# Dense products in plain float32 in place of three products of split halves

**Profile.** One profiled execution on the slowest core, in us unless ns is written; L12 is line 12 of the kernel. 1 busy time (PEld: TensorE's weight loads), 2 busy tenths in 40 slices (PEclk: granted clock), 3 DMA queues, 4 the chain that ended last, 5 costly groups with the idle time before them and its releaser, 6 DMA issues.

```text
span 864.5 us, 21584 instructions
## 1 busy us (share of the span) xinstructions
PE 848.3 (98%) x9400; PEld 821.1 (95%) x9400; DVE 526.6 (61%) x1099; ACT 325.4 (38%) x569; POOL 276.7 (32%) x290
## 2 busy tenths in 40 slices
PE   6999999999999999999999999999999999999997
PEld 5889999999999999999999999999999999999997
DVE  6785829456347437518607507659777857767762
ACT  3453313223123213213303312255465746555732
POOL 2452424424315315404604402320242324233301
PEclk9999999999999999999999999999999999999999
DMA  6941212203103102202201000193576748666720
GB/s 236 367 141 46 67 47 75 85 11 102 48 10 108 51 1 84 84 1 76 74 20 39 2 1 29 34 418 142 193 280 261 306 189 313 245 264 241 311 88 23
DMA packets 24576, 110.53 MB, mean 128 GB/s; under 512 B 3528, under 2 KB 12380, under 8 KB 19618
## 3 DMA queue, kind: packets, MB, share of 16 engines
q1 hardware_dynamic: 20370, 98.12, 31.3%
q0 software_dynamic: 3968, 10.84, 3.3%
q10 hardware_dynamic: 144, 0.20, 0.1%
HBM read 99.69 MB, written 10.83 MB: 128 GB/s over the span
## 4 chain that ended last, share of the span: by engine, by line
PE 83%; DVE 1%; issue 0%; POOL 0%; ACT 0%; POOLq 0%
PE bank L539 29%; PE bank L579 15%; PE bank L1363 15%; PE bank L1320 12%; PE bank L1339 3%; PE bank L423 2%; PE bank L471 1%; PE bank L466 1%; PE bank L1300 1%; PE bank L431 1%; PE bank L452 1%; PE bank L1348 1%; PE bank L489 1%; PE bank L1286 0%; PE bank L1269 0%
## 5 line engine op out<-in xcount | busy, mean ns | idle before, releaser
L539 PE MATMUL bank<-xnt_hi,wgv_hi 128*128 128x384 f32 (+1 forms) x648 | 212.5, 328 | 0.6 <-DVE xnt_lo L774 0.3
L539 PE MATMUL bank<-xnt_hi,wgv_lo 128*128 128x384 f32 (+1 forms) x648 | 206.4, 319 | 0.0
L539 PE MATMUL bank<-xnt_lo,wgv_hi 128*128 128x384 f32 (+1 forms) x648 | 206.2, 318 | 0.0
L948 POOL TENSOR_TENSOR hid_lo<-h,hid_hi 128x384 fp32r<-128x384 f32 (+1 forms) x108 | 104.2, 969 | 284.0 <-ACT hid_hi L662 284.0
L855 DVE TENSOR_TENSOR sig<-bank,sig 128x384 f32<-128x384 f32 (+1 forms) x108 | 54.7, 506 | 168.5 <-ACT sig L666 166.3
L539 PEld LDWEIGHTS bank<-xnt_hi,wgv_hi 128*128 128x128 f32 x648 | 123.0, 190 | 4.2 <-issue 1.2
L539 PEld LDWEIGHTS bank<-xnt_lo,wgv_hi 128*128 128x128 f32 x648 | 123.3, 190 | 0.0
L539 PEld LDWEIGHTS bank<-xnt_hi,wgv_lo 128*128 128x128 f32 x648 | 123.1, 190 | 0.0
L1724 POOL DMA_INDIRECT out<-ey,row_token x31 | 41.8, 1348 | 206.9 <-DVE ey L1644 195.0
L666 ACT ACTIVATE sig<-bank 128x384 f32<-128x384 f32 (+1 forms) x108 | 49.2, 456 | 154.4 <-PE bank L539 154.4
L579 PE MATMUL bank<-wo_hi,hid_hi 128*128 128x400 f32 x288 | 99.8, 346 | 0.4 <-POOL hid_lo L948 0.3
(11 more groups left out here) (210 smaller groups left out, 1568.2 us busy)
## 6 DMA issues: line engine op xcount, KB each, us to landing
w_raw<-w SPq DMA_DIRECT2D x38, 1536.0 KB, 9.7
unit<-qka SPq DMA_DIRECT2D x22, 768.0 KB, 4.3
x_rows<-y SPq DMA_DIRECT2D x24, 192.5 KB, 2.7
vals<-v SPq DMA_DIRECT2D x24, 192.0 KB, 2.4
turned_too<-wo_turned SPq DMA_DIRECT2D x3, 576.0 KB, 10.6
landing<-wg SPq DMA_DIRECT2D x2, 768.0 KB, 10.8
landing<-wv SPq DMA_DIRECT2D x2, 768.0 KB, 11.8
land_d<-wo SPq DMA_DIRECT2D x2, 576.0 KB, 6.4
```

The lines of the kernel that those rows point to most:

```text
L539: mm = pe.matmul(gv_bank(k)[w][:, cols], wp[:, w, k, kc, :], xp[:, h, kc, cols], start=(kc == 0 and n == 0), stop=(kc == KC - 1 and n == 2))
L948: pool.tensor_tensor(hidden(hid_lo, i)[:, k, cols], h32[:, k % 2, cols], hidden(hid_hi, i)[:, k, cols].bitcast(F32), ALU.subtract)\
```

**Timings so far.**

| what | before |
|---|---|
| time, median of 3 | 868.52 us (866.85 to 869.28) |
| profiled execution: its own time, its span | 866.32 us, 864.5 us |
| TensorE matmul busy | 848.3 us (98%), 9400 instructions |
| VectorE, ScalarE, GpSimd busy | 526.6 (61%), 325.4 (38%), 276.7 us (32%) |
| chain that ended last | TensorE 83% of the span; L539 29%, L579 15%, L1363 15%, L1320 12%, L1339 3% |
| granted TensorE clock, whole run | 0.995 |

**Task.**

```python
def reference(q, k, v, alpha, moe_w_gate, moe_w_val, moe_w_out, moe_rms_g, moe2_w_gate, moe2_w_output_gate, moe2_w1, moe2_w2):
    # q, k, v, alpha: 4 x 8 x 768 x 48
    for t in range(768):
        state = alpha[:, :, t, :, None] * state + einsum('bhd,bhe->bhde', k[:, :, t], v[:, :, t])
        y[:, :, t] = einsum('bhd,bhde->bhe', q[:, :, t], state)
    x = y.transpose(0, 2, 1, 3).reshape(3072, 384)
    xn = x / sqrt(mean(x * x, -1) + 1e-6) * moe_rms_g
    g = xn @ moe_w_gate                                    # 384 x 1536
    x = (g * sigmoid(g) * (xn @ moe_w_val)) @ moe_w_out    # 1536 x 384
    logits = x @ moe2_w_gate                               # 8 experts
    e_idx = argmax(logits, axis=1)
    gate_w = softmax(logits)[arange(3072), e_idx]
    eom = sigmoid(x @ moe2_w_output_gate)
    for e in range(8):
        mask = e_idx == e
        h = maximum(x[mask] @ moe2_w1[e], 0)               # 384 x 1024
        out[mask] = gate_w[mask, None] * eom[mask, e, None] * (h @ moe2_w2[e])
```

**Change tried.** Every dense product is one plain float32 product, with no high and low parts and none of the instructions that made them. The dense weights go by DMA straight to the buffers from which TensorE reads them; before, they landed in staging buffers. Expert weights are read from the ring into which they are loaded. The narrow slots use the form of the wide ones, with 128 moving columns, and their hidden rows are not transposed. The attention stages of the next step are spread over later chunks, the last transposition coming after the first tile's projection.

```diff
-        def passes(w_hi, w_lo, x_hi, x_lo):
-            return (w_hi, x_hi), (w_hi, x_lo), (w_lo, x_hi)
...
                     if first and k % PIECE == 0:
-                        pe.wait_ge(piece_lo, 2 * (k // PIECE) + w + 1)
+                        pe.wait_ge(piece_in[2 * (k // PIECE) + w], 16)
                     for kc in range(KC):
-                        for n, (wp, xp) in enumerate(passes(wgv_hi, wgv_lo, xnt_hi, xnt_lo)):
-                            mm = pe.matmul(gv_bank(k)[w][:, cols], wp[:, w, k, kc, :], xp[:, h, kc, cols],
-                                           start=(kc == 0 and n == 0), stop=(kc == KC - 1 and n == 2))
+                        mm = pe.matmul(gv_bank(k)[w][:, cols], wgv[:, w, k, kc, :], xnt[:, h, kc, cols],
+                                       start=(kc == 0), stop=(kc == KC - 1))
...
-                    for n, (hp, wp) in enumerate(passes(hidden(hid_hi, i), hidden(hid_lo, i), wo_hi, wo_lo)):
-                        mm = pe.matmul(to[:, 0:WIDE], hp[:, k, P * t:P * t + P], wp[:, k, :],
-                                       start=(k == 0 and n == 0), stop=(k == FC - 1 and n == 2))
+                    mm = pe.matmul(to[:, 0:WIDE], hid[:, k, P * t:P * t + P], wo_sb[:, k, :],
+                                   start=(k == 0), stop=(k == FC - 1))
                 mm.then_inc(y1_ready, 1)
...
             for t in range(SIZES[i]):
                 project(t)
+                if t == 0:
+                    for (b, c), _ in STAGES[i].get(AFTER, ()):
+                        pe_turn_x(pe, b, c)
...
-                dve.tensor_tensor(h32[:, k % 2, cols], gv_bank(k)[1][:, cols], sig[:, k % 2, cols], ALU.mult)\
+                dve.tensor_tensor(hid[:, k, cols], gv_bank(k)[1][:, cols], sig[:, k % 2, cols], ALU.mult)\
                    .then_inc(h_ready, 1)
...
-                pool.wait_ge(hid_hi_ready, FC * i + k + 1)
-                pool.tensor_tensor(hidden(hid_lo, i)[:, k, cols], h32[:, k % 2, cols], hidden(hid_hi, i)[:, k, cols].bitcast(F32),
-                                   ALU.subtract)\
-                    .then_inc(hid_ready, 1)
...
-                def hidden_wide(s):
-                    pe.wait_ge(rows_hi, s + 1)
+                def hidden(s):
+                    n = P * tiles_of(s)
+                    pe.wait_ge(rt_copied, s + 1)
+                    pe.wait_ge(w1_in[s % RAW], 16 * (s // RAW + 1))
...
+                        for k in range(KC):
+                            mm = pe.matmul(eh_b[f // 2][:, at:at + n], w1_ring[:, s % RAW, f, k, :], rows_t[:, k, 0:n],
+                                           start=(k == 0), stop=(k == KC - 1))
...
-                def hidden_narrow(s):
...
-                                mm = pe.matmul(eh_b[half][:, :], xp[:, k, 0:P], wp[:, f, k, :],
-                                               start=(k == 0 and n == 0), stop=(k == KC - 1 and n == 2))
...
-                def turn_hidden(s):
...
-                        for n, (hp, wp) in enumerate(passes(eh_hi, eh_lo, w2_hi[:, s % 2], w2_lo[:, s % RAW])):
-                            mm = pe.matmul(ey_b[o % 2][:, 0:DM], hp[:, s % 2, k, P * t:P * t + P], wp[:, k, :],
-                                           start=(k == 0 and n == 0), stop=(k == EC - 1 and n == 2))
+                        mm = pe.matmul(ey_b[o % 2][:, 0:DM], eh[:, s % 2, k, P * t:P * t + P], w2_ring[:, s % RAW, k, :],
+                                       start=(k == 0), stop=(k == EC - 1))
```

More of the change, by code:

```diff
@@ L245, in shared @@
             return made
[L248 to L259, removed]
+        FREE_ROWS = 3 * STEP_T * DM + 4 * STEP_N + WIDE
+        (wgv, _, zeros, turned_too, kept), (w1_ring, w2_ring) = shared(
+            [("wgv", [P, 2, FC, KC, P], F32), ("wgv_rest", [P, RAW * (EC * KC * P + EC * DM) - 2 * FC * KC * P - FREE_ROWS], F32),
+             ("zeros", [P, WIDE], F32), ("turned_too", [P, 3, STEP_T, DM], F32), ("kept", [P, 4, STEP_N], F32)],
+            [("w1_ring", [P, RAW, EC, KC, P], F32), ("w2_ring", [P, RAW, EC, DM], F32)])
+        xnt = sb("xnt", [P, 2, KC, STEP_N])
+        sig = sb("sig", [P, 2, STEP_N])
+        second_masked = sb("second_masked", [P, 2, PAIRS, P])
         attention, routing = shared(
@@ L277, in build @@
         (unit, vals, khat, qhat, whole, inv_whole, kt, masked, state, sprime, xn, rms_sb, wr_sb) = attention
-        (rows, is_row, rows_t_hi, rows_t_lo, tiles_in, tiles_cum, rank, first_col, pos, prow, nth, col, start, pos_i, row_i,
+        (rows, is_row, rows_t, tiles_in, tiles_cum, rank, first_col, pos, prow, nth, col, start, pos_i, row_i,
          full_i, full_pairs, full_cum, taken, taken_at, so_far, first_end, first_e) = routing
[L282 to L291, removed]
+        (wo_sb, hid), expert = shared(
+            [("wo_sb", [P, FC, WIDE], F32), ("hid", [P, FC, STEP_N], F32)],
+            [("eh", [P, 2, EC, SLOT], F32), ("ey", [P, EY_RING, DM], F32), ("in_col", [P, UNITS, COLS_LEFT], F32R),
              ("pairs_end", [P, SLOTS, EXPERTS], F32), ("singles_end", [P, SLOTS, EXPERTS], F32),
@@ L371, in build @@
         SCORES, VALUES, TURN = range(3)
+        AFTER = FC
         def stages(i):
             if i == 0:
-                at = ((2, 4, 6), (7, 9, 11))
+                at = ((2, 4, 6), (7, 10, AFTER))
             elif SIZES[i + 1] == 2:
-                at = ((1, 3, 5), (7, 9, 11))
+                at = ((1, 4, 7), (7, 10, AFTER))
             elif SIZES[i] == 2:
-                at = ((0, 1, 3), (4, 5, 7), (8, 9, 11))
+                at = ((0, 2, 4), (4, 6, 8), (8, 11, AFTER))
             else:
-                at = ((1, 2, 3), (5, 6, 7), (9, 10, 11))
-            return {k: (units_ahead(i)[n], stage) for n, ks in enumerate(at) for stage, k in enumerate(ks)}
+                at = ((1, 3, 5), (5, 7, 9), (9, 11, AFTER))
+            found = {}
+            for n, ks in enumerate(at):
+                for stage, k in enumerate(ks):
+                    found.setdefault(k, []).append((units_ahead(i)[n], stage))
+            return found
         STAGES = [stages(i) for i in range(STEPS - 1)] + [{}]
-        ROUTER_AT = {4: (0, 1), 5: (2, 3)}
+        ROUTER_AT = {5: (0, 1), 6: (2, 3)}
         FOLD_AT = 8
[L388 to L391, removed]
         def put_off(i, b, c):
@@ L572, in project @@
                         if first:
-                            pe.wait_ge(router_lo, 1)
+                            pe.wait_ge(router_out, 1)
                     if first and t == 0 and k % OUT_PIECE == 0:
-                        pe.wait_ge(piece_lo, GV_PIECES + k // OUT_PIECE + 1)
-                    if t == 0 and k in (0, FC - 2, FC - 1):
-                        pe.wait_ge(hid_ready, FC * i + max(k + 1, FC - 2))
-                    for n, (hp, wp) in enumerate(passes(hidden(hid_hi, i), hidden(hid_lo, i), wo_hi, wo_lo)):
-                        mm = pe.matmul(to[:, 0:WIDE], hp[:, k, P * t:P * t + P], wp[:, k, :],
-                                       start=(k == 0 and n == 0), stop=(k == FC - 1 and n == 2))
+                        pe.wait_ge(piece_in[GV_PIECES + k // OUT_PIECE], 16)
+                    if t == 0 and k == FC - 1:
+                        pe.wait_ge(h_ready, FC * i + FC)
+                    mm = pe.matmul(to[:, 0:WIDE], hid[:, k, P * t:P * t + P], wo_sb[:, k, :],
+                                   start=(k == 0), stop=(k == FC - 1))
                 mm.then_inc(y1_ready, 1)
@@ L608, in act_squares, with act_x @@
                 .then_inc(ss_ready, 1)
-        def act_xhi(act, b, c, of=xt_b):
+        def act_x(act, b, c, of=xt_b):
             act.wait_ge(xt_ready, un(b, c) + 1)
             parity, t = place_in_step(b, c)
[L614 to L622, removed]
+            act.activation(xnt[:, parity, :, P * t:P * t + P],
+                           of[:, 0:DM].rearrange("p (k t) -> p k t", k=KC), ACT.Copy).then_inc(xnt_ready, 1)
         def act_router(act, n):
@@ L632, in act_router_out @@
             act.wait_ge(router_in_place, 1)
[L633 to L640, removed]
+            act.activation(wo_sb[:, :, DM:], router_rows_b[:, 0:FC * 2 * EXPERTS].rearrange("p (f e) -> p f e", f=FC),
+                           ACT.Copy).then_inc(router_out, 1)
         def act_gates(act, i):
@@ L666, in act_step @@
                 act.activation(sig[:, k % 2, cols], gv_bank(k)[0][:, cols], ACT.Sigmoid).then_inc(sig_ready, 1)
-                if k:
-                    upper(k - 1)
                 if k == 1 and not first:
                     act_gates(act, i - 1)
-                if first and k == ROUTER_SPLIT_AT:
-                    act_router_hi(act)
-                if first and k in PIECE_AT:
-                    act_piece(act, PIECE_AT[k])
-                if k in STAGES[i]:
-                    (b, c), stage = STAGES[i][k]
+                for (b, c), stage in STAGES[i].get(k, ()):
                     if stage == SCORES:
@@ L681, in act_step @@
                     else:
-                        act_xhi(act, b, c)
```

(208 more changed lines are left out.)

157 lines of the change are left out of this document (14 added, 143 removed).

**Predicted.** TensorE, busy in 98% of the span, was taken to bound the kernel. Terms of +106, +50, +47 and +1 made +204 us, with perhaps 4 us back at the start: 1070 us predicted, range 1040 to 1100.

**After the run.** Slower: a run takes 17.7% more time than it did.

The changed kernel took 1022.71 us (median of 4 runs, 1020.48 to 1023.17) against 868.43 us for the kernel before (866.85 to 869.28), a ratio of 1.1774 with a 95% interval of 1.175 to 1.1798. That is 154 us more. The profiled execution has a span of 1020.7 us, the one before 864.5 us.

The account below looks back on a forecast made before the run.

Parts of the forecast that it names:

- Main cause: Dense products on TensorE: plain float32 costs 0.676 us against 0.52 at 384 columns; terms +106, +50 and +47 us.
- the records would come in twos: TensorE trace: each plain float32 call is two matmuls, as four warm-up calls were recorded as eight.
- The rival: Dense products: two instructions at the split form's pace, each saving a third, about 640 us; faster was given 2%.
- the pace of plain float32: TensorE matmul starts: 0.225 us for 256 columns, 0.88 ns a column, twice for each product.
- the cleaner pace: TensorE matmul starts: 0.217 us, from the group of two warm-up calls, would make the total about 30 us less.
- The four-thirds rule: Dense products: a pace of 0.234 us, four thirds of the split form, would add about 25 us.
- What goes elsewhere: Halving and subtracting on ScalarE, VectorE and GpSimd: off the path except at the start, perhaps 4 us back.
- Narrow slots: Seven narrow slots: about 30 us of 512-column instructions become 38 us of 128-column products, 56 transposes dropped: +1 us.
- one of the worries of the prediction: 128-column products: being held up by their weight loads could add 20 us.

**Why the prediction was right in its way and wrong in its size.**

**Main cause, forecast rightly.** TensorE bounds this kernel (98% busy before and after), and a plain float32 product costs it more than the three float32r products which it replaces: at 384 columns two halves of 0.322 us, 0.644 us, against three instructions of 0.173, 0.520 us. The count in the code falls to a third, the time on the engine grows by 24%. With nothing but this form changed in the old kernel, all splits still made, it took 1028.4 us against 868.4. With only the form put back in the changed kernel it took 887.9 against 1022.7. The full change moved 868.4 to 1022.7 us.

**That the records would come in twos, forecast rightly.** The warm-up calls of the kernel before were plain float32 and stood twice in the trace; the changed kernel has 1296 records for 648 gate and value products. The rival, that the doubling was an artefact of the warm-up and the kernel would take about 640 us, fell with that count.

**The step that failed: the pace of plain float32, 0.225 us for 256 columns, 0.88 ns a column.** A half measured 0.216 us for 256 columns, 0.322 for 384 and 0.336 for 400: 0.84 ns a column. The prediction took the middle of two groups of warm-up calls in the trace of before. The group of four calls gave 0.230 as a mean; seen in narrow windows its second instruction starts at 12.74 us, 0.32 after the first, and from there each is 0.21 to 0.22 after the last:

```profile
12.42 0.48 PE L1226 MATMUL bank<-con 128*128 128x256 f32 x1
...
12.74 0.59 PE L1226 MATMUL bank<-con 128*128 128x256 f32 x2
...
12.96 0.59 PE L1226 MATMUL bank<-con 128*128 128x256 f32 x2
...
13.18 0.59 PE L1226 MATMUL bank<-con 128*128 128x256 f32 x2
```

One late start at the switch from other work had been averaged over the seven distances of a short group, and the mean had a part in the pace charged to some 3,000 instructions. The group of two calls, 0.217, was the clean one. At 384 columns a product then costs 0.124 us more than before where 0.156 was forecast, at 256 columns 0.080 where 0.099 was, at 400 columns 0.125 where 0.164 was. Over 680, 504 and 288 products these are 22, 10 and 11 us: 43 us of the 47 by which 1070 missed 1023. Two of the 43 are not the pace of plain float32: the split form at 400 columns was taken at 0.54 us and measured 0.547.

**The range.** The prediction itself worked out that the cleaner pace, 0.217 us, would take 30 us off, which is 1040, and set the low end of the range there, at the answer of one bound with nothing below it. A range whose end is the answer of a bound that was read from a row is too narrow on that side.

**The four-thirds rule was not a floor.** Four passes against three suggests a ratio of 1.33, and the prediction priced it as its upper case. The measured ratio is 1.24 at 384 columns, because the three are dearer than they look: float32r is 7% slower than bfloat16 (0.174 us for 384 columns on an idle core, where bfloat16 takes 0.163), and a quarter of a plain product is not (0.161). The 25 us of that upper case hold for four thirds of each width's own price; a pace of 0.234 us for 256 columns, kept to at every width, would be 36 us.

**What goes elsewhere, forecast as worth 4 us at the start, where TensorE was to wait for the first split pieces.** The size came near, but that wait is hardly in the trace. TensorE waits 10.4 us in all before and 10.3 us after; before, at most 0.2 us of it are for the low parts of the gate and value weights and 0.5 us for those of the output weights. The first gate and value product starts 0.7 us sooner (26.85 to 26.14 us): TensorE had waited 1.9 us for the low part of the normalised rows, and waits 1.1 us for the rows themselves. Another 1.7 us, an estimate, are TensorE's clock: in the profiled execution of the kernel before, the mean granted clock is 0.63 from 26 to 30 us and 0.95 from 30 to 34, which is 3.4 us at 1.2 GHz in place of 2.4; after the change it is 1.00 in both. TensorE had been busy in 5.1 of the ten us from 16 to 26 in both kernels, so why it fell in one of them is open. Taking away every split and the narrow form's transposes in the plain form was worth 5.7 us by the medians (1028.4 to 1022.7), and most of it is transposes, TensorE's own work: a narrow slot's first product went from 6.0 to 5.4 us, 5 us over seven slots. VectorE lost 216 us of work, ScalarE 167 and GpSimd 124, and hardly any of it had been on the path: of the chain that ended last before, VectorE has 1% and the other two 0%.

**Narrow slots.** Forecast as even (+1 us); the traces say 4.2 us and 0.88 us of transposes a slot before and 5.4 after, 2 us more over seven slots. The evenness belongs to the plain form: with three float32r instructions the same wide form cost 8.0 us a slot, and that kernel was 19.5 us slower than the one before. That loads of weights could hold up the plain 128-column products, one of the worries of the prediction, came to little: their halves took 0.112 us, 0.87 ns a column where the wider ones took 0.84.

**Left open.** The prices sum to 162 us and the spans differ by 156. Some 2 us are float32r gate and value products of 256 columns, which started 0.120 us apart and are priced at 0.117; 0.7 is the sooner start and 1.7 the clock; the rest was not traced. Why float32r starts no oftener than every 0.111 us at 128 columns was not isolated; it was not tried with fewer weight columns at that width.

**What to carry to other kernels.**

On an engine that is busy in 98% of the span, price a change of number format by the distance between starts of the old and the new form, not by how many calls the code has: here one call in place of three was 24% dearer. Take that distance from the inside of a run of like instructions; a short group's mean takes in the late start at its edge, and the error is multiplied by every instruction of the kernel. And price the work of engines off the path by what TensorE waits for them, not by its size: nearly half of the work of three engines, 507 us, and 56 transposes were worth some 6 us together here, most of it the transposes.

**What the runs showed of the hardware that was not expected.**

- float32r is no single pass at the full pace: 0.229 us for 512 columns and 0.174 for 384, against 0.216 and 0.163 in bfloat16, on an idle core with the granted clock at its full level, 2.4 GHz. Repeating the same operands (0.175) or loading 32 weight columns (0.173) leaves it as it is. The Trainium skill, page "TensorE: Matmul & The Clock Gate", section "Back-to-back issue gap", gives the columns over 2.4 and 2.5 ns more for an isolated gap, so an estimate of 215.8 ns at 512 and 162.5 at 384: bfloat16 agrees in this case's run, float32r does not. For a sustained stream of loads and matmuls the same section gives about 131 ns at 512 columns; no form here comes near it, and the measurement decides.
- Float32r with 128 moving columns costs nearly as much as with 256: 0.111 against 0.120 us. The narrow form, with the tokens stationary and 512 weight columns moving, avoids this at 0.234 us for four times the columns. The same page, section "LDWEIGHTS (loading the stationary operand)", gives weight columns over 1.2 as the nanoseconds of a load; the estimate for 128 is 107 ns, close to 0.111, which fits a load that bounds but is not shown to by any run here; the trace's own records of these loads last 0.19 us each and overlap the matmuls (0.10 us in bfloat16).
- A half of a plain float32 product and float32r meet at 128 columns (0.112 and 0.111 us), so there three float32r instructions (0.33 us) are dearer than one plain product (0.22 us), the reverse of 384 columns (0.52 and 0.64 us).
